# An expert's second-weight low parts shared between GpSimd and VectorE in an attention and mixture-of-experts kernel

## The edit

GpSimd makes the low parts of blocks 0 to 3 alone. VectorE makes those of blocks 4 to 7, each directly behind the cast that makes the block's high part. The semaphore of the low parts becomes two, and those that wait for it (TensorE, and the loads) wait for the one that the block has.

```diff
-        w2_low = sem("w2_low")
+        w2_low_pool = sem("w2_low_pool")
+        w2_low_dve = sem("w2_low_dve")
...
                 for c in range(C2):
-                    sp.wait_ge(w2_low, C2 * e + c + 1)
+                    if c < HALF_C:
+                        sp.wait_ge(w2_low_pool, HALF_C * e + c + 1)
+                    else:
+                        sp.wait_ge(w2_low_dve, HALF_C * e + c - HALF_C + 1)
                     load_w2(e + 1, c)
...
                 pool.wait_ge(tile_done, first + 1)
-                for c in range(C2):
-                    if c < HALF_C:
-                        pool.wait_ge(w2_high_act, HALF_C * e + c + 1)
-                    else:
-                        pool.wait_ge(w2_high_dve, HALF_C * e + c - HALF_C + 1)
-                    pool.tensor_tensor(w2_lo[c][:], w2_raw[c][:], w2_hi[c][:].bitcast(F32), ALU.subtract).then_inc(w2_low, 1)
+                for c in range(HALF_C):
+                    pool.wait_ge(w2_high_act, HALF_C * e + c + 1)
+                    pool.tensor_tensor(w2_lo[c][:], w2_raw[c][:], w2_hi[c][:].bitcast(F32), ALU.subtract).then_inc(w2_low_pool, 1)
...
                 for c in range(HALF_C, C2):
                     dve.wait_ge(w2_loaded[c], 16 * e + 16)
                     dve.tensor_copy(w2_hi[c][:], w2_raw[c][:]).then_inc(w2_high_dve, 1)
+                    dve.wait_ge(w2_high_dve, HALF_C * e + c - HALF_C + 1)
+                    dve.tensor_tensor(w2_lo[c][:], w2_raw[c][:], w2_hi[c][:].bitcast(F32), ALU.subtract).then_inc(w2_low_dve, 1)
...
             def down_block(e, c):
-                pe.wait_ge(w2_low, C2 * e + c + 1)
+                if c < HALF_C:
+                    pe.wait_ge(w2_low_pool, HALF_C * e + c + 1)
+                else:
+                    pe.wait_ge(w2_low_dve, HALF_C * e + c - HALF_C + 1)
```

## The computation

```python
def _moe2_ref(x, w_gate, w_output_gate, w1, w2):   # N, D, E, F = 1792, 768, 8, 1024
    e_idx = np.argmax(x @ w_gate, axis=1)
    ...
    for e in range(E):
        mask = e_idx == e
        h = np.maximum(x[mask] @ w1[e], 0.0)
        ye = h @ w2[e]
        out[mask] = gate_w[mask, None] * eom[mask, e, None] * ye

def reference(...):
    attn_out = _attn_ref(q, k, v, g_q, g_k)         # 4 batches, 12 heads, 448 positions, 64 wide
    x = attn_out, heads side by side: 1792 x 768
    x = _moe_ref(x, w_in, w_out)                    # dense layer: relu(x @ w_in)**2 @ w_out, 2048 wide
    return _moe2_ref(x, ...)
```

## Where the time went without the edit

| | |
|---|---|
| median of 3 runs | 1196.67 us (1195.88 to 1197.43) |
| the profiled execution | 1194.48 us, span 1192.8 us |
| busy, share of the span: TensorE | 1122.8 us, 94% |
| VectorE | 646.7 us, 54% |
| ScalarE | 607.4 us, 51% |
| GpSimd | 511.1 us, 43% |
| chain that ended last, by engine | TensorE 78%, GpSimd 8%, VectorE 5%, issue 3%, ScalarE 2% |
| the same, line 619 (w2 low parts on GpSimd) | 7% |

### Profiler output for the unedited kernel

How to read it: one execution, slowest core, us unless ns; L and a number is a source line. 1 busy time by engine, 2 the same in 40 slices (tenths; PEclk the granted TensorE clock), 3 DMA queues, 4 the chain that set the end, 5 groups by cost and what they waited for, 6 DMA issues and landing times.

```text
span 1192.8 us, 17668 instructions
## 1 busy us (share of the span) xinstructions
PE 1122.8 (94%) x5480; PEld 940.1 (79%) x5481; DVE 646.7 (54%) x1025; ACT 607.4 (51%) x991; POOL 511.1 (43%) x374
## 2 busy tenths in 40 slices
PE   4999999999999999999999999993999969999997
PEld 3666666666799999999999999993788857988786
DVE  6888888888355546454645542324441584242441
ACT  5888888887444435544444424322451534242451
POOL 6444555453445324453444422231642476014642
PEclk9999999999999999999999999997899989999999
DMA  2243222223233323325233434512653577125611
GB/s 71 62 125 85 57 58 58 58 58 106 91 107 122 112 80 107 106 82 177 79 106 106 152 133 171 189 56 74 225 188 115 186 275 248 52 92 199 237 40 53
DMA packets 118695, 140.14 MB, mean 117 GB/s; under 512 B 30739, under 2 KB 90643, under 8 KB 118656
## 3 DMA queue, kind: packets, MB, share of 16 engines
q1 hardware_dynamic: 113264, 120.81, 31.3%
q0 software_dynamic: 2800, 11.71, 2.6%
q10 hardware_dynamic: 2592, 7.12, 1.8%
HBM read 124.74 MB, written 16.17 MB: 118 GB/s over the span
## 4 chain that ended last, share of the span: by engine, by line
PE 78%; POOL 8%; DVE 5%; issue 3%; ACT 2%; ACTq 1%; DMA 1%; SPq 0%; POOLq 0%; DVEq 0%
PE banks L1217 12%; POOL w_lo L619 7%; PE banks L1313 7%; PE banks L1320 7%; PE banks L1317 7%; PE banks L1254 7%; PE banks L1256 7%; PE banks L1255 7%; PE banks L1378 5%; PE banks L1179 3%; PE banks L1202 3%; PE banks L1203 3%; ACT w_hi L831 2%; PE banks L1365 2%; PE banks L1367 2%
## 5 line engine op out<-in xcount | busy, mean ns | idle before, releaser
L551 POOL TENSOR_TENSOR wout_lo<-w_raw,wout_hi 128x768 fp32r<-128x768 f32 x64 | 119.2, 1863 | 269.1 <-ACT wout_hi L722 262.9
L619 POOL TENSOR_TENSOR w_lo<-w_raw,w_hi 128x768 fp32r<-128x768 f32 x64 | 135.8, 2155 | 118.0 <-ACT w_hi L835 115.7
L1217 PE MATMUL banks<-prob,v_ones 112*128 112x448 f32 x384 | 167.9, 541 | 0.7 <-ACT even_raw L669 0.7
L938 DVE TENSOR_TENSOR g_raw<-g_raw 128x448 f32<-128x448 f32 x64 | 53.7, 839 | 167.9 <-ACT g_raw L732 167.9
L1313 PE MATMUL banks<-g_hi,wout_lo 128*128 128x448 f32 x384 | 144.0, 375 | 0.0
L1254 PE MATMUL banks<-xhi,win_lo 128*128 128x448 f32 (+1 forms) x384 | 141.0, 367 | 1.1 <-DVE logits L981 1.1
L1317 PE MATMUL banks<-g_lo,wout_hi 128*128 128x448 f32 x384 | 141.9, 369 | 0.0
L1320 PE MATMUL banks<-g_hi,wout_hi 128*128 128x448 f32 x384 | 141.8, 369 | 0.0
L1255 PE MATMUL banks<-xlo,win_hi 128*128 128x448 f32 (+1 forms) x384 | 140.4, 366 | 0.0
L1256 PE MATMUL banks<-xhi,win_hi 128*128 128x448 f32 (+1 forms) x384 | 140.3, 365 | 0.0
L510 POOL TENSOR_TENSOR rrms<-msq,neg_half 112x8 f32<-112x8 f32 x48 | 78.6, 1638 | 127.4 <-DVE msq L872 127.2
(11 more groups left out here) (169 smaller groups left out, 2312.7 us busy)
## 6 DMA issues: line engine op xcount, KB each, us to landing
w_raw<-in_moe_w_in_dram SPq DMA_DIRECT2D x64, 384.0 KB, 4.0
w_raw<-in_moe_w_out_dram SPq DMA_DIRECT2D x64, 384.0 KB, 4.5
w_raw<-in_moe_w_dram SPq DMA_DIRECT2D x48, 512.0 KB, 5.9
w_raw<-in_moe_w_dram SPq DMA_DIRECT2D x64, 384.0 KB, 4.5
xrow<-sorted_rows ACTq DMA_DIRECT2D x18, 386.0 KB, 3.1
qk_raw<-in_q_dram SPq DMA_DIRECT2D x48, 112.0 KB, 2.3
qk_raw<-in_k_dram SPq DMA_DIRECT2D x48, 112.0 KB, 2.2
v_ones<-in_v_dram SPq DMA_DIRECT2D x48, 112.0 KB, 2.5
```

Of the source, the lines that this page charges most:

```text
L551: pool.tensor_tensor(wout_lo[c % 2][:], w_raw[c % RAW][:, 1], wout_hi[c % 2][:].bitcast(F32), ALU.subtract).then_inc(w_out_low, 1)
L619: pool.tensor_tensor(w2_lo[c][:], w2_raw[c][:], w2_hi[c][:].bitcast(F32), ALU.subtract).then_inc(w2_low, 1)
L1217: mm = pe.matmul(weigh, v_ones[r][:, t], prob[m % 3][:, t], start=(t == 0), stop=(t == TB - 1))
```

## On the chip

Slower: a run takes 4.2% more time than it did.

The changed kernel takes 1245.78 us, median of 4 runs (1245.26 to 1248.2), against 1196.28 us for the kernel before beside it: ratio 1.0418, 95% interval 1.04 to 1.0436. It is slower by about 50 us. The profiled execution has a span of 1244.1 us.

The account below looks back on a forecast made before the run. At expert boundaries, VectorE's added work, contending with GpSimd, was to delay h_lo for TensorE: seven boundaries at 5 us lose 35, less 7 for one-tile experts, net 28 us slower. It predicted 1225 us, range 1192 to 1250.

Parts of the forecast that it names:

- What TensorE waited for: Second stage of an expert's first tile: three waits per expert on GpSimd's low parts, 2.4 us per expert, would go.
- That the two engines contend: Expert boundary: VectorE's casts and subtractions beside GpSimd's four take 10.9 us in place of 1.96, 7.2 beyond the slack.
- the 1.8 us behind h_lo: Expert boundary: slack between the end of VectorE's first h_lo at 1154.8 and TensorE's need at 1156.62.
- Half clock: Each expert boundary: 7.2 us of delay, TensorE gets back 2.2, so 5 us lost.
- How many boundaries: Expert boundaries: seven, at 5 us each, lose 35 us.
- The crowded stretch: Experts with one tile: GpSimd is done before the next expert's w1 subtractions begin, 7 us gained.
- The other side: Expert boundaries: without contention VectorE is 1.9 us late, 2.4 come back; kernel near 1186 us; faster by over 0.2%: 0.22.

## Review

### Why the direction was right and the loss nearly twice as large as forecast

The prediction said 1225 us, a loss of 28 us; the kernel took 1245.8, a loss of 49.5.

**Main cause.** VectorE makes each low part directly behind its cast and waits for that cast. At this short gap GpSimd, whose own four subtractions are issued 0.7 us before VectorE's first cast, gets in, and from then on the two engines take turns. VectorE's eight operations take 12.1 us in place of the 5.9 that they take without GpSimd beside them, h_lo comes late, and TensorE stands idle for 7.2 us at each of eight experts and then works at half clock. Four runs show it. With GpSimd held back until VectorE was done, the kernel took 1197.7 us instead of 1245.8. With the same eight operations on VectorE arranged so that none waits for its predecessor, it took 1189.0 or 1189.9. With a single such wait put back, 1244.0.

**What TensorE waited for (right).** The prediction read 2.4 us of waits for GpSimd per expert and said they would go. They went: at the last expert, w2 blocks 2 to 7 took 6.58 us (1212.58 to 1219.16), where before they took 8.65 (1159.16 to 1167.81), so 2.07 us came back.

**That the two engines contend (right), by how much (nearly, with luck).** The prediction put VectorE's eight operations at 10.9 us and TensorE's start on w2 at 7.2 us later. They took 12.1 us. Measured from VectorE's first cast, TensorE started 13.63 us later (1194.24 to 1207.87) where it had been 6.24 (1150.38 to 1156.62): 7.4 us. That 7.2 came so near is partly luck, as two errors cancel. The eight operations took 1.2 us more than forecast. And before the first h_lo VectorE used to wait 1.19 us for ScalarE's h_hi, slack that was not counted beside the 1.8 us behind h_lo. The pair of a cast and a subtraction beside GpSimd was taken as 3.4 us from means of the crowded stretch (1.3 us a cast, 1.36 a smaller subtraction), but such a mean mixes two lengths, casts of 0.55 and 2.17 us and subtractions of 0.68 and 2.35. A pair that is held up took 4.64 us (1197.20 to 1201.84). The Trainium skill, "SBUF — State Buffer", section "Who interferes with whom", says that a VectorE instruction with two SBUF inputs, or in a 2-port mode, and a GpSimd instruction that reads SBUF exclude each other for a whole instruction. The trace agrees: a cast of 0.55 us takes 2.2 beside GpSimd, and a subtraction of 0.96 takes 2.46, 1.5 to 1.65 us more each time, just under the 1.8 us of a GpSimd subtraction alone.

**Half clock (the step that failed).** The sum said each boundary loses 7.2 less 2.2, so 5 us. It left out what the idle time does to TensorE. The trace of the kernel before had it in plain sight: behind a wait of 4.7 us for h_lo in its crowded stretch, matmuls ran at a granted clock of 0.50 (the matmul behind the wait; then the stretch, with busy times of TensorE's matmuls, weight loads, VectorE, ScalarE and GpSimd, the granted clock, DMA share and GB/s).

```profile
977.22 1.00 PE L1378 MATMUL banks<-w_hi,h_lo 128*128 128x384 f32 x2 [4.67 <-DVE h_lo L1148]
...
977.10:981.40 4.30, 4.18 (x13) 4.09 (x14) 0.87 (x2) 0.00 (x0) 3.30 (x4) 0.50 1.03 412
```

After the change this happens at every expert: from the start on w2 through the turning of h, 4.71 us (1207.87 to 1212.58) against 2.54 (1156.62 to 1159.16), 2.17 us more. So a boundary costs 7.4 + 2.2 - 2.1 = 7.5 us. The Trainium skill, "TensorE: Matmul & The Clock Gate", section "What's actually happening", has the clock gated by how busy the array has been lately; 0.56 in the idle stretch, 0.50 behind it and 1.00 later agree.

**How many boundaries (the second part of the miss).** The prediction took seven; the wait comes at all eight experts. 8 x 7.5 = 60 us, with the last boundary's price at all of them.

**The crowded stretch (right).** The prediction took 7 us off because GpSimd would be done before the next expert's w1 subtractions begin where experts have one tile. From the first to the last of three VectorE cast groups there, the kernel before took 52.0 us (940.87 to 992.86), the changed one 58.6 (956.45 to 1015.09): 6.65 more, where two boundaries would cost 15. That is 8.3 us gained. 60 less 8.3 is 51.6; the spans differ by 51.3. Outside that stretch the distance from one expert's casts to the next, or to the end, grew by 6.7 to 7.5 us.

**The other side (real, but not for this kernel).** The prediction's strongest way to a faster kernel was that the engines would not contend, near 1186 us. They do contend. But with VectorE's eight operations in an order without a break it was GpSimd that waited, and 1189.0 and 1189.9 us were measured with two such orders. The prediction treated contention as a matter of both being busy at once. What it could have seen in the trace of the kernel before: at the last boundary VectorE's four casts took 1.96 us, unstretched, with GpSimd's subtraction already issued, while in the crowded stretch two of four were stretched. Which engine had to wait was the open question, and here the new waits on the casts settled it.

**What stays open.** Why one gap is enough for the two to take turns until GpSimd is done, although the later VectorE operations need not wait for one another, wasn't shown. An order without a break does not keep GpSimd out in every case: twice in the crowded stretch of the kernel before (at 960.43 and 971.56 us) VectorE's next operation came without a break and was stretched from 0.68 us to 2.35, and from 0.55 to 2.17. There GpSimd had been issued 0.37 and 0.32 us before that operation, and in the changed kernel and the rearranged ones 0.10 to 0.13 us before the next one. Whether this moment decides wasn't tried. Nor was the change tried with the four subtractions behind h_lo.

### What to carry to other kernels

When work goes from GpSimd to VectorE while GpSimd keeps the rest, look at what both do in the same microseconds, and at what stands behind it in VectorE's order. If VectorE is the one on the path, keep its run of operations free of waits on its own last result; one operation in between was enough here. Then look in the trace which engine is stretched, as such an order alone does not ensure that it is GpSimd. Read the length of single operations for this, not a mean of stretched and unstretched ones. And when a new wait of several microseconds falls on TensorE, add the half-clock matmuls behind it to the price, from rows of a like wait.

### What the runs showed of the hardware that was not expected

- With the four casts ahead of the four subtractions, GpSimd's subtraction, issued 0.7 us ahead of VectorE's first cast (1143.37 and 1144.07) while VectorE was at its w1 subtractions, did not finish until VectorE's run of eight was over: 7.8 us against 1.8 alone. Being issued before VectorE's next nine operations did not give it the turn.
- A break of about 0.03 us in VectorE's records, from one wait for its own last operation, changed the kernel from 1189.9 to 1244.0 us.
- In the kernel before, GpSimd got in twice without any break on VectorE (VectorE's next operations at 960.43 and 971.56 us took 2.35 and 2.17 us), issued 0.37 and 0.32 us before them.
- That wait by itself is cheap: without GpSimd beside it a pair of cast and subtraction repeats every 1.46 us (1151.90 to 1153.36), and with no such wait eight operations take 5.4 us, 1.34 a pair.
